# Attention and two feed-forward layers: other start of the first pair of heads (where its queries are loaded, zero products ahead of it, first maxima from PSUM, staggered ranking)

**Profiler page.** One profiled execution on the slowest core, in us unless ns is written; L12 is line 12 of the kernel. 1 busy time (PEld: TensorE's weight loads), 2 busy tenths in 40 slices (PEclk: granted clock), 3 DMA queues, 4 the chain that ended last, 5 costly groups with the idle time before them and its releaser, 6 DMA issues.

```text
span 650.2 us, 10854 instructions
## 1 busy us (share of the span) xinstructions
PE 610.3 (94%) x4176; PEld 506.1 (78%) x4176; DVE 424.1 (65%) x847; ACT 350.8 (54%) x630; POOL 286.6 (44%) x281
## 2 busy tenths in 40 slices
PE   6688689999988999999998999999999999999997
PEld 5555566677766788878776878899999999999996
DVE  5999999999999899999999006564321122212111
ACT  3889876678877777777776543453222112121111
POOL 0446677759999897788868660000000000000000
PEclk9997889999999999999999999999999999999999
DMA  8998941342203432133340342730011000010001
GB/s 274 382 375 302 322 175 33 107 143 77 79 22 105 141 86 81 58 96 112 114 131 21 110 170 81 267 123 1 1 49 49 0 1 1 0 49 1 1 1 48
DMA packets 30930, 68.06 MB, mean 105 GB/s; under 512 B 2720, under 2 KB 7328, under 8 KB 30752
## 3 DMA queue, kind: packets, MB, share of 16 engines
q1 hardware_dynamic: 30880, 67.38, 30.5%
HBM read 53.22 MB, written 14.16 MB: 104 GB/s over the span
## 4 chain that ended last, share of the span: by engine, by line
PE 59%; DVE 30%; POOL 6%; issue 3%; ACT 1%; DMA 0%; ACTq 0%; SPq 0%; POOLq 0%
DVE top L736 16%; DVE work L744 14%; PE ps L1022 8%; PE ps L1020 8%; PE ps L1021 8%; PE ps L949 4%; PE ps L1034 4%; PE ps L1035 4%; PE ps L1033 4%; PE ps L913 3%; PE ps L915 3%; PE ps L914 3%; PE ps L883 2%; PE ps L848 2%; PE ps L952 2%
## 5 line engine op out<-in xcount | busy, mean ns | idle before, releaser
L736 DVE MAX8 top<-work 128x8 f32<-128x576 f32 x216 | 152.2, 747 | 0.0
L796 DVE TENSOR_TENSOR ab<-ps,a_sb 128x384 f32<-128x384 f32 x36 | 20.1, 558 | 134.3 <-PE ps L1022 134.3
L744 DVE MATCH_REPLACE8 work<-top,work 128x576 f32<-128x576 f32 x144 | 106.0, 744 | 0.0
L457 POOL TENSOR_TENSOR p_sb<-s_sb,p_sb 128x576 f32<-128x576 f32 x72 | 101.9, 1428 | 6.0 <-ACT p_sb L564 6.0
L1020 PE MATMUL ps<-y_parts,wab 128*128 128x384 f32 x288 | 97.2, 338 | 0.0
L1022 PE MATMUL ps<-y_parts,wab 128*128 128x384 f32 x288 | 96.6, 336 | 0.0
L1021 PE MATMUL ps<-y_parts,wab 128*128 128x384 f32 x288 | 96.4, 335 | 0.0
L570 ACT ACTIVATE p_sb<-p_sb,neg_max 128x576 f32<-128x576 f32 x72 | 56.1, 779 | 47.7 <-POOL p_sb L457 47.6
L913 PE MATMUL ps<-win_hi,xT_parts 128*128 128x512 f32 x144 | 60.4, 419 | 6.6 <-POOL xT_parts L474 4.4
L564 ACT ACTIVATE p_sb<-s_sb,kth_big 128x576 f32<-128x576 f32 x72 | 55.1, 784 | 19.0 <-POOL neg_max L452 19.0
L705 ACT ACTIVATE ab_hi<-ab 128x384 fp32r<-128x384 f32 x36 | 18.9, 525 | 78.0 <-DVE ab L796 78.0
(11 more groups left out here) (96 smaller groups left out, 1355.6 us busy)
## 6 DMA issues: line engine op xcount, KB each, us to landing
v_sb<-in_v SPq DMA_DIRECT2D x36, 320.0 KB, 2.9
s_dram<-keep_sb SPq DMA_DIRECT2D x16, 576.0 KB, 4.8
s_sb<-s_dram SPq DMA_DIRECT2D x16, 576.0 KB, 3.8
k_sb<-in_kT SPq DMA_DIRECT2D x23, 288.0 KB, 4.1
win_raw<-in_w_in SPq DMA_DIRECT2D x4, 1024.0 KB, 8.7
wout_raw<-in_w_out SPq DMA_DIRECT2D x4, 1024.0 KB, 6.3
wab_raw<-in_w_a SPq DMA_DIRECT2D x8, 384.0 KB, 3.9
wab_raw<-in_w_b SPq DMA_DIRECT2D x8, 384.0 KB, 6.0
```

The costliest lines, as they stand in the source:

```text
L457: nc.gpsimd.tensor_tensor(p_sb[:, chain.par, c, :], s_sb[:, chain.slot, c, :], p_sb[:, chain.par, c, :], ALU.subtract).then_inc(masked, 1)
L736: largest = nc.vector.max(top32[:, pair.par, c, 8 * r:8 * r + 8], work[:, c, :] if r else s_sb[:, pair.slot, c, :])
L744: nc.vector.match_replace(work[:, c, :], top32[:, pair.par, c, 8 * r:8 * r + 8], work[:, c, :] if r else s_sb[:, pair.slot, c, :], -3.0e38)\
```

**Starting point.**

- median of 3 executions: 650.07 us (649.85 to 651.4)
- the profiled execution, its own time: 651.94 us
- its span, first to last instruction: 650.2 us
- busy PE, DVE, ACT, POOL: 610.3, 424.1, 350.8, 286.6 us
- mean granted TensorE clock: 0.983

**Computes.**

```python
def _attn_ref(q, k, v):                        # B, H, S, D = 2, 8, 576, 64
    scores = (1.0 / np.sqrt(D)) * np.matmul(q, k.transpose(0, 1, 3, 2))
    kth = np.partition(scores, -32, axis=-1)[..., -32:-31]
    scores = np.where(scores >= kth, scores, -1000000000.0)
    attn = np.exp(scores - np.max(scores, axis=-1, keepdims=True))
    attn = attn / (np.sum(attn, axis=-1, keepdims=True) + 1e-09)
    return np.matmul(attn, v)

x = attn_out.transpose(0, 2, 1, 3).reshape(1152, 512)
h = x @ w_in                                   # 512 to 2048
x = (np.maximum(h, 0.0) + alpha * np.minimum(h, 0.0)) @ w_out
out = ((x @ w_a) * (x @ w_b)) @ w_o            # 512 to 1536 to 512
```

**Change tried.** Four things are done, all for pair 0. The load of its queries is issued by ACT's queue, no longer by SP's, where it stood ahead of both loads of keys. DVE first sets 128 columns of `work` to zero, and PE then multiplies these zeros by themselves six times into a bank that nothing reads (bank `T`), ahead of the first scores. DVE takes the first maximum of both heads, and the first replacement of head 0, from PSUM; ACT's two copies to `s_sb` are still made, since later stages and head 1's first replacement read them, but wait for DVE's steps (`rank_step`, by the table `FIRST_RANK`). And DVE's fourteen operations of the pair stand in another order.

```diff
+        warm_set = sem("warm_set")
...
+        FIRST_RANK = {at: n + 1 for n, at in enumerate((
+            "max 0 0", "put 0 0", "max 1 0", "max 0 1", "put 1 0", "put 0 1", "max 1 1", "max 0 2",
+            "put 1 1", "put 0 2", "max 1 2", "put 1 2"))}
...
-            sp.dma_start(q_sb[:, 0, :], qT[0]).then_inc(q0_in, 16)
             sp.dma_start(k_sb[0:D, 0, :], kT[0, 0, 0:D]).then_inc(k0_half_in, 16)
             sp.dma_start(k_sb[D:P, 0, :], kT[0, 0, D:P]).then_inc(kq_in[0], 16)
...
             def copy_first(c):
                 at = SC[1 - c] + c * S
-                if c == 0:
-                    act.wait_ge(half_scored, 1)
-                else:
-                    act.wait_ge(scored, 1)
+                act.wait_ge(rank_step, FIRST_RANK["max 1 0" if c else "put 0 0"])
                 nc.scalar.activation(s_sb[:, 0, c, :], flat[:, at:at + S], ACT.Copy).then_inc(copied, 1)
...
+            nc.scalar.dma_start(q_sb[:, 0, :], qT[0]).then_inc(q0_in, 16)
             for c in range(2):
                 copy_first(c)
...
-            for i in range(FIRST_STEP, N_PAIRS):
+            def first_scores(c):
+                at = SC[1 - c] + c * S
+                return flat[:, at:at + S]
+
+            def first_largest(c, r):
+                if r == 0 and c == 0:
+                    dve.wait_ge(half_scored, 1)
+                elif r == 0:
+                    dve.wait_ge(scored, 1)
+                else:
+                    dve.wait_ge(rank_step, FIRST_RANK[f"put {c} {r - 1}"])
+                largest = nc.vector.max(top32[:, 0, c, 8 * r:8 * r + 8], work[:, c, :] if r else first_scores(c))
+                if 8 * r + 8 < TOPK:
+                    largest.then_inc(rank_step, 1)
+                else:
+                    largest.then_inc(ranked, 1)
+
+            def first_replace(c, r):
+                if r == 0 and c == 1:
+                    dve.wait_ge(copied, 2)
+                dve.wait_ge(rank_step, FIRST_RANK[f"max {c} {r}"])
+                nc.vector.match_replace(work[:, c, :], top32[:, 0, c, 8 * r:8 * r + 8],
+                                        work[:, c, :] if r else s_sb[:, 0, c, :] if c else first_scores(c),
+                                        -3.0e38).then_inc(rank_step, 1)
+
+            nc.vector.memset(work[:, 0, 0:P], 0.0).then_inc(warm_set, 1)
+            first_largest(0, 0)
+            first_replace(0, 0)
+            first_largest(1, 0)
+            first_largest(0, 1)
+            first_replace(1, 0)
+            first_replace(0, 1)
+            first_largest(1, 1)
+            first_largest(0, 2)
+            first_replace(1, 1)
+            first_replace(0, 2)
+            first_largest(1, 2)
+            first_largest(0, 3)
+            first_replace(1, 2)
+            first_largest(1, 3)
+            for i in range(FIRST_STEP + 1, N_PAIRS):
                 rank(pair(i + 2), pair(i))
...
+            pe.wait_ge(warm_set, 1)
+            for n in range(6):
+                nc.tensor.matmul(ps[:, T, 0:P], work[:, 0, 0:P], work[:, 0, 0:P], start=True, stop=True)
             pe.wait_ge(ident_step, 2)
             score(pair(0))
```

**After the run.** The edit hardly moved the run time (-0.17%).

| | before | changed |
|---|---|---|
| median of 22 executions each | 649.78 us (649.09 to 651.5) | 648.84 us (647.62 to 650.41) |
| the profiled execution, its own time | 651.94 us | 648.73 us |
| its span | 650.2 us | 646.9 us |
| VectorE's first maximum | 7.07 us | 6.24 us |
| VectorE begins pair 1 | 17.55 us | 16.33 us |

The changed kernel takes 0.9983 of the time before, with a 95% interval of 0.9976 to 0.999: some 1.1 us less (0.94 by the two medians). The interval leaves no change out, and the gain is within the 0.3% that the prediction calls no change. The forecast was 2.0 us. The two spans differ by 3.3 us, three times as much, and the first thing to learn here is where the surplus lies.

A forecast was written before the change was run, and what follows sets the result against it. VectorE, hardly idle for 350 us, was taken to bound the kernel. Starting 1.22 us earlier, plus 0.35 (clock rise) and 0.83 (idle time), less 0.37 (new waits), takes 2.0 from 650.07: 648.1 us, range 646.9 to 650.1.

The forecast's parts named there:

- Bounded by VectorE from pair 0 on, and passed on: VectorE has hardly any idle time for 350 us, so pair 1's start 2.0 us earlier reaches the end.
- made but not passed on: Rival, chance 0.12: a transfer or copy in the first 80 us holds the gain back; 648.7 us, at worst 650.0.
- the prediction's own signs: Trace signs: VectorE's first maximum at 5.2 to 5.9 us, pair 1 at 15.2 to 15.9, same shift at 218.75.
- The loads, 0.45 us earlier: At the start, queries on ScalarE's queue let the first keys issue earlier; TensorE's first product could begin at 3.65 us.
- The zeros' end at 3.87 us: Ahead of pair 0's scores, twelve instructions of 0.2125 us from 0.97 plus 0.35 end 0.2 us later than the loads.
- the rival of long zeros: Chance 0.12: the zeros before pair 0's scores last until 5.3 us and the gain is lost; 649.8 us.
- loads that don't overlap: Rival, chance 0.06: weight loading and multiplying don't overlap, zeros end at 7.8 us; 651.3 to 652.3 us.
- Behind a running series head 0's scores take 1.91: On TensorE, scores directly behind the zeros save the 0.35 us start of a series: 1.91 us, not 2.26.
- The rise, 0.35 us "in the middle": TensorE's clock rising during head 0's scores gives 0 to 0.69 us; the middle, 0.35, was counted.
- The fourteen operations, 10.02 us: VectorE's pair 0: a regular pair's 9.65 us, plus 0.22 for two dependent places and 0.15 for a third wait.
- Reads of PSUM cost nothing: VectorE's three pair 0 operations reading PSUM add nothing; by the skill's rule an estimated 0.19 us more.
- The sum: VectorE begins pair 1 at 15.5 us where it was 17.55, 2.0 us earlier, giving 648.1 us.

The follow-up runs named there:

- e5: The changed kernel with four more maxima of head 0's scores, which nothing needs, on VectorE behind its first one: median 651.2 us, ratio to before 1.0016.
- e6: The changed kernel with the second of pair 0's four ranking rounds left out for both heads: median 646.14 us, ratio to before 0.9936.
- e3: The changed kernel without zeros and with the queries' load back on SP; order and PSUM maxima kept: median 649.17 us, ratio to before 0.9992.
- e1: The changed kernel without the six products of zeros and the setting of memory ahead of them: median 648.76 us, ratio to before 0.9984.
- e2: The changed kernel with the queries' load back on SP's queue ahead of the keys, zeros kept: median 649.31 us, ratio to before 0.9989.
- e7: The changed kernel with four products of zeros and not six: median 648.43 us, ratio to before 0.9982.
- e9: The changed kernel without the products of zeros, measured a second time: median 649.02 us, ratio to before 0.9991.
- e8: The changed kernel again, without an edit: median 648.68 us, ratio to before 0.9983.
- e10: The changed kernel with four products of zeros, measured a second time: median 648.62 us, ratio to before 0.9979.
- e4: The changed kernel with only the staggered order left: copies and their readers as before, no zeros, queries on SP: median 649.47 us, ratio to before 1.0.

**Why the prediction was right in its mechanism and off in its size.**

Forecast 648.1 us, measured 648.84, within the range of 646.9 to 650.1. That says little: the range holds the kernel before as well, and part of the nearness is luck, since the median of the kernel before came out at 649.78 in the 22 executions and not at the 650.07 that the forecast starts from. The gain is half of what was forecast.

**Bounded by VectorE from pair 0 on, and passed on:** right. The shift of 1.22 us at pair 1 is 1.20 to 1.23 up to pair 18, and e5 and e6 show that what is added or taken at the start arrives. The rival "made but not passed on" did not come about, though the wait that it feared, for `alpha`, is there. That the shift would be found unaltered at 218.75 and in the span was too much to ask of one profile: it is 1.71 and 3.3 there, of which 1.5 is the clock near 355 us and 0.5 likely the clock near 90. By the prediction's own signs the start was missed: it gave 5.2 to 5.9 for the first maximum and 15.2 to 15.9 for pair 1, and 6.24 and 16.33 came. Two statements on the way were off without harm. The copies of pair 0 were done at 9.21 and not at 8.5, so TensorE began pair 1's scores at 9.36 and not at 8.67, but their copy still ended 3.3 us before VectorE wanted it. And the keys of head 1 were issued at 1.36, when SP was done with the first issue, not at 1.18; their products began at 4.32, forecast 4.95, and were wanted at 7.78.

**The loads, 0.45 us earlier:** right by itself and wrong in the sum. e3 to e1 gives 0.42. But the scores of the changed kernel wait for the zeros, and there the move brings 0.1 (e2).

**The zeros' end at 3.87 us:** 3.98 by the chain, and the scores' first product at 3.91. The forecast took this for 0.2 later than the loads; they were in place earlier than it thought. In the four profiles with six zeros and the queries on ACT's queue TensorE's wait for its loads ended at 3.33 to 3.49. In e1, e7 and e9 the scores start 0.06 us behind the end of that wait, so they could have started 0.37 to 0.53 us sooner. The rate was right: twelve take 2.93 us, against 0.35 + 12 x 0.2125 = 2.90. The weight loads lie beside the products, as the transposes had shown. Neither the rival of long zeros nor that of loads that don't overlap came about.

**"Behind a running series head 0's scores take 1.91":** this is the step that failed. They took 2.30 us behind the zeros and 2.27 from a standing start (e1, e3). The 0.35 us for the start of a series, which was taken off, is paid again. The timeline of the changed kernel has the first of the four products at 0.90 us:

```profile
3.91 0.90 PE L889 MATMUL ps<-k_sb,q_sb 64*128 64x320 f32 x1
```

In the earlier trace rows it is 0.87, with nothing running in front. The 0.35 was the remainder of 2.26 less the columns' time, called a start because it was there; nothing had shown that a series in front would take it away. The starts of the single instructions in the trace show where it lies. Head 0's four begin at 3.91, 4.61, 5.14 and 5.57 and end at 6.20. The later spacings, 0.53 and 0.43, are the columns' time of 320 and 256. The first is 0.16 longer, and the last instruction is listed with 0.63 us, 0.20 more than its columns' time. In e1, from a standing start, it is 3.63, 4.29, 4.82, 5.25 and 5.88: 0.13 at the front and 0.20 at the end. So more than half of the 0.35 stands behind the last columns, in either series (VectorE began 0.04 behind that end in both), and the rest was paid again. VectorE so began at 6.24 and not at 5.85: 0.39 lost, of which 0.04 is the start at 3.91.

**The rise, 0.35 us "in the middle":** the mechanism exists and the size was an average over cases of which one is common. No rise in time in four of five profiles, 0.28 in the fifth. The likeliest case was none. The Trainium skill ("TensorE: Matmul & The Clock Gate", Part 1) says that the number of slow products at a kernel's start varies from run to run; the two profiles of the changed kernel agree, 0.63 and 0.38 us for the same product. So such a rise belongs in the range, not in the predicted time.

**The fourteen operations, 10.02 us:** 10.09, and 10.09 or 10.10 in e1, e2, e3, e7, e8, e9 and e10. Both dependent places cost what was said (the replacement came at T + 0.80, forecast T + 0.79), the wait ahead of head 1's first replacement came at T + 3.01 (T + 2.99), and the idle 0.72 us were filled.

**Reads of PSUM cost nothing:** right. Groups by line of the changed kernel, up to 18 us (busy us, mean ns):

```profile
L763 DVE MAX8 top<-work 128x8 f32<-128x576 f32 x6 | 4.3, 748 | 0.0
L763 DVE MAX8 top<-ps 128x8 f32<-128x576 f32 x2 | 1.5, 760 | 5.2 <-PE ps L889 5.2
```

12 ns more for a maximum, and 746 against 742 ns for a replacement: under 0.03 us for three. The rule of the Trainium skill that was weighed in the prediction ("VectorE: DVE Perf Modes", section on the TRN2 errata) would have made it an estimated 0.19; the measurement decides.

**The sum:** 2.03 forecast for pair 1, less 0.35 (no rise), 0.39 (no running series) and 0.07 (10.09 for 10.02) is 1.22, as measured. In the medians 0.94 of it is left, 0.28 short, about what one kernel's median moves between two measurements (648.84 and 648.68; 648.76 and 649.02).

**What to carry to other kernels.**

Where an engine is busy from its first operation to the middle of the program, every tenth at its start counts, but only the engine's own start in the trace shows tenths: the medians here scatter by as much. Work put in front of a critical operation must end before that operation's inputs arrive; behind six products the scores here start some 0.4 to 0.5 us later than their inputs allow, behind four they don't. Before two profiles are subtracted, look for the place where their shift jumps, and ask whether another execution of either kernel does the same.

**What was not expected of the hardware.**

- A series of products on TensorE that starts directly behind another one, on other operands, took as long as from a standing start: 2.30 us against 2.27 for the same four instructions. In the changed kernel the scores' first product starts 0.35 us after the last product of zeros, where the zeros follow each other in 0.21, though the wait for its operands had ended 0.58 us before. Why was not tried.
- Six products of zeros, 2.9 us of work, led to a rise of the clock in time for 1 of 5 profiles. Without zeros no rise came by then in five profiles (before, e1, e3, e4, e9), with four in neither of two. That zeros count as work for the clock is likely from e8 and e5, where it rose 1.62 and 2.60 us after the scores' start; in the ten others the first rise came more than 8 us after it.
- The granted clock's column reads 1.00 over the first 8 us, while the same product took 0.63 us there and 0.38 in e8: in every profile it reads 1.00 up to the trace's first record of the clock. At a program's start the clock is to be read from the duration of a known product.
- Near 355 us the clock was at 0.50 to 0.74 of a stretch in three profiles (before, e1, e6), at 1.00 in the others, and VectorE's wait behind it was 10.12 to 10.16 us and not 8.55 to 8.58. What decides it in an execution stays open.
